# Attention kernel: value products of tiles 4 to 11 with v as the weights, and scores of the first tiles with two heads in two row halves

**Profiler page.** The page is one execution under the profiler, slowest core; times in us unless marked ns, Lnnn a source line. Parts: engine busy times, 40 slices in busy tenths (PEclk is TensorE's granted clock), DMA queues, the critical chain, the costliest instruction groups (busy, mean ns, idle before and its releaser), DMA issues.

```text
span 600.0 us, 8515 instructions
## 1 busy us (share of the span) xinstructions
PE 588.9 (98%) x2950; PEld 498.5 (83%) x2950; DVE 304.3 (51%) x716; ACT 244.7 (41%) x540; POOL 250.4 (42%) x246
## 2 busy tenths in 40 slices
PE   8899999999999999989999999999999999999997
PEld 7888888888888888878888887888888888888886
DVE  6689699577878997543220116862221323231012
ACT  4677575665657564424544445221111111111100
POOL 5853576868586776547667766200000000000000
PEclk9999999999999999999999999999999999999999
DMA  8751656466454623223554544210210112010001
GB/s 179 171 119 43 180 136 155 110 142 152 113 142 105 159 72 93 84 70 115 149 152 138 145 144 122 85 57 1 83 59 0 70 48 83 9 71 0 1 0 71
DMA packets 107836, 57.42 MB, mean 96 GB/s; under 512 B 54676, under 2 KB 96148, under 8 KB 107796
## 3 DMA queue, kind: packets, MB, share of 16 engines
q1 hardware_dynamic: 103280, 55.07, 34.5%
q10 hardware_dynamic: 4516, 1.84, 1.1%
HBM read 50.59 MB, written 9.44 MB: 100 GB/s over the span
## 4 chain that ended last, share of the span: by engine, by line
PE 91%; DVE 4%; ACT 2%; DMA 1%; issue 1%; POOL 1%; ACTq 0%; DVEq 0%
PE ps L749 27%; PE ps L750 27%; PE ps L751 27%; PE ps L851 5%; PE ps L816 2%; PE ps L829 1%; PE ps L771 1%; ACT probs L1155 1%; DMA k_raw<-in_k 1%; DVE probs L1428 1%; POOL w_lo_a L665 1%; DVE recip L1494 1%; DMA stage<-in_moe_w_ch 1%; DVE x L1701 0%; DVE qT_lo L1454 0%
## 5 line engine op out<-in xcount | busy, mean ns | idle before, releaser
L665 POOL TENSOR_TENSOR w_lo_a<-stage,w_hi_a 128x512 fp32r<-128x512 f32 x94 | 124.5, 1345 | 32.9 <-ACT w_hi_a L1106 32.2
L749 PE MATMUL ps<-xT_hi,w_hi_a 128*128 128x512 f32 (+1 forms) x240 | 93.7, 390 | 1.9 <-DVE hT_lo L1542 1.7
L1684 DVE SCALAR_TENSOR_TENSOR hT_lo<-ps,hT_hi 128x512 fp32r<-128x512 f32 x36 | 24.9, 692 | 137.3 <-ACT hT_hi L1292 137.3
L751 PE MATMUL ps<-xT_hi,w_lo_a 128*128 128x512 f32 (+1 forms) x240 | 93.4, 389 | 0.0
L750 PE MATMUL ps<-xT_lo,w_hi_a 128*128 128x512 f32 (+1 forms) x240 | 93.4, 389 | 0.0
L749 PE MATMUL ps<-w_hi_a,hT_hi 128*128 128x512 f32 x232 | 92.4, 398 | 0.0
L751 PE MATMUL ps<-w_hi_a,hT_lo 128*128 128x512 f32 x232 | 90.5, 390 | 0.0
L750 PE MATMUL ps<-w_lo_a,hT_hi 128*128 128x512 f32 x232 | 90.5, 390 | 0.0
L1292 ACT ACTIVATE hT_hi<-ps 128x512 fp32r<-128x512 f32 x36 | 21.5, 598 | 168.1 <-PE ps L751 168.1
L1446 DVE STREAM_TRANSPOSE probsT<-probs 32x256 f32<-32x256 f32 (+1 forms) x212 | 70.5, 333 | 8.4 <-ACT probs L1155 5.6
L1155 ACT ACTIVATE probs<-probs,neg_max 128x256 f32<-128x256 f32 (+1 forms) x96 | 46.4, 485 | 32.9 <-DVE neg_max L1428 32.8
(11 more groups left out here) (144 smaller groups left out, 1028.7 us busy)
## 6 DMA issues: line engine op xcount, KB each, us to landing
stage<-in_moe_w_ch SPq DMA_DIRECT2D x120, 256.0 KB, 2.9
vt<-in_v SPq DMA_DIRECT2D x12, 256.0 KB, 3.3
q_blk<-q_laid SPq DMA_DIRECT2D x12, 256.0 KB, 4.0
x_spill<-xc SPq DMA_DIRECT2D x12, 256.0 KB, 2.1
out<-x SPq DMA_DIRECT2D x12, 256.0 KB, 2.1
q_laid<-in_q SPq DMA_DIRECT2D x48, 32.0 KB, 2.7
k_laid<-in_k SPq DMA_DIRECT2D x48, 32.0 KB, 2.8
xc<-k_laid SPq DMA_DIRECT2D x12, 128.0 KB, 3.1
```

What stands on the lines that cost most here:

```text
L665: nc.gpsimd.tensor_tensor(w_lo(u), stage[:, u % 3, :], w_hi(u).bitcast(F32), ALU.subtract).then_inc(split, 1)
L749: pe.matmul(dst, a_hi, b_hi, start=first, stop=False)
L751: return pe.matmul(dst, a_lo, b_hi, start=False, stop=last)
L1684: V.scalar_tensor_tensor(hT_lo[:, f % 2, :], ps[:, H2_BANK + f % 2, :], 0.0, hT_hi[:, f % 2, :].bitcast(F32), ALU.max, ALU.subtract).then_ ...
```

**Timings so far.**

- median of 3 runs: 601.06 us (600.69 to 601.51)
- the profiled execution: 601.83 us, span 600.0 us
- PE busy: 588.9 us, 98%
- PE weight load busy: 498.5 us, 83%
- DVE busy: 304.3 us, 51%
- ACT busy: 244.7 us, 41%
- POOL busy: 250.4 us, 42%
- the chain that ended last: PE 91%, DVE 4%, ACT 2%

**Task.**

```python
scores = (q @ k.T) / 8 - slope[h] * dist           # keep: the first n_global keys and a causal window of n_local
scores = where(keep, scores, -1e9)
a = exp(scores - max(scores)); a = a / (sum(a) + 1e-9)
x = a @ v                                          # heads side by side: (2, 768, 512)
xn = (x - mean(x)) / sqrt(var(x) + 1e-6) * g_ln
x = x + maximum(xn @ w_ch1, 0) @ w_ch2             # 512 -> 2048 -> 512
u = x + (maximum(x.T @ w_tok1, 0) @ w_tok2).T      # over positions, 768 -> 256 -> 768
out = u + maximum(u @ w3, 0) @ w4                  # 512 -> 1536 -> 512
```

**Modification.** From tile 4 on, `values` takes v's 64 columns as the weights and the turned probabilities (128 columns) as the moving side, so that the output comes out turned, two heads in the two halves of the partitions. DVE turns it in 32x32 blocks, SP stores it to DRAM in four pieces, ACT loads it back as a tile and scales it head by head. The turn of x comes behind the first half of `outward1`, for most tiles a round later. For steps 0 to 19 q is stored once, without zeros, and the scores of two heads are 64-row matmuls that alternate between the halves of the rows and between two banks. Scores of a step now wait for the bias of the step before it, where they waited for that of two steps before.

```diff
+        def score_columns(g, a):
+            w = P if (g // PAIRS) % T == 0 else W
+            return ps[:, (0, S_BANK)[a], 0:w] if g <= ALONE else ps[:, S_BANK, a * w:(a + 1) * w]
...
-                kind, n = ("x", n - 1) if j == (2 if g < STEPS else 1) else ("", 0)
+                kind, n = ("x", n - 1) if j == (2 if n % CT == 0 else 3) else ("", 0)
...
+            def spill_out(n):
+                sp.wait_ge(o_turned, n - CT + 1)
+                strips = o_spill[n - CT].rearrange("(i r) (a b c) -> b r a i c", r=GLOB, a=KC, c=GLOB)
+                for b in range(LANES):
+                    sp.dma_start(strips[b], x[b * GLOB:(b + 1) * GLOB, n, :].rearrange("p (a i c) -> p a i c", a=KC, c=GLOB)
+                                 ).then_inc(o_spilled, 16)
...
-            for half in (qT_hi, qT_lo):
-                zeros = nc.gpsimd.memset(half[:, 1].rearrange("p b a c -> p (b a c)").bitcast(F32), 0.0)
-            zeros.then_inc(q_zeroed[1], 1)
...
+            def zero_other_heads(n):
+                pool.wait_ge(scores_ready, PAIRS * (n - 1))
+                pool.wait_ge(split, AHEAD)
...
-                last = g - 2 if g < ALONE else g - 1
-                if last >= 0:
-                    pe.wait_ge(biased, last + 1)
+                if g:
+                    pe.wait_ge(biased, g)
...
+                if g <= ALONE:
+                    for q_half, k_half_of, start, stop in ((qT_hi, kT_hi, True, False), (qT_hi, kT_lo, False, False),
+                                                           (qT_lo, kT_hi, False, True)):
+                        for a, rows in enumerate(heads):
+                            mm = pe.matmul(score_columns(g, a), q_half[rows, n % 2, pair, 0, :],
+                                           k_half_of[rows, n % 2, pair, keys], start=start, stop=stop)
...
+                if n >= CT:
+                    for j in range(2 - m, 2):
+                        tile = n - 1 + j
+                        for a in range(2):
+                            h = 2 * pair + a
+                            mm = pe.matmul(ps[a * D:(a + 1) * D, O_BANK, pair * P:(pair + 1) * P],
+                                           vt[:, tile % 3, h * D:(h + 1) * D], probsT[:, g % 2, 2 * a + j, :],
+                                           start=j == 2 - m, stop=j == 1)
+                    mm.then_inc(pv_done, 1)
+                    return
...
+                outward1(r - 1, range(CT // 2))
+                if g + 1 < STEPS:
+                    scores(g + 1)
                 if extra_of(g)[0] and g < STEPS + PAIRS:
...
-                outward1(r - 1, range(CT // 2))
-                if g + 1 < STEPS:
-                    scores(g + 1)
...
+                if n < T - 1:
+                    nc.scalar.copy(qT_hi[:, n % 2, :, 0, :], turned).then_inc(q_hi_ready, 1)
+                    return
...
+            def place_out(n):
+                act.wait_ge(o_spilled, 16 * LANES * (n - CT + 1))
+                act.dma_start(x[:, n, :], o_spill[n - CT]).then_inc(o_placed, 16)
+
+            def scale_out(n):
+                act.wait_ge(o_placed, 16 * (n - CT + 1))
+                act.wait_ge(recip_ready, n + 1)
+                for h in range(H):
+                    head = x[:, n, h * D:(h + 1) * D]
+                    c = nc.scalar.activation(head, head, ACT.Copy, scale=recip[:, n % 2, h:h + 1])
+                c.then_inc(x_ready, 1)
...
-                if r:
-                    extra(g)
+                if g % PAIRS == 1 and CT <= g // PAIRS - 1 < TT:
+                    place_out(g // PAIRS - 1)
...
+                if g % PAIRS == 1 and CT <= g // PAIRS - 1 < TT:
+                    scale_out(g // PAIRS - 1)
...
+                if r:
+                    extra(g)
...
-            for half in (qT_hi, qT_lo):
-                zeros = V.memset(half[:, 0].rearrange("p b a c -> p (b a c)").bitcast(F32), 0.0)
-            zeros.then_inc(q_zeroed[0], 1)
...
+                if n < T - 1:
+                    V.tensor_tensor(qT_lo[:, n % 2, :, 0, :], turned, qT_hi[:, n % 2, :, 0, :].bitcast(F32), ALU.subtract
+                                    ).then_inc(qT_ready, 1)
+                    return
...
+                if n >= CT:
+                    V.transpose(x[:, n, :], ps[:, O_BANK, :]).then_inc(o_turned, 1)
+                    return
...
+                    if g % PAIRS == 2 and CT <= g // PAIRS - 1 < TT:
+                        center_tile(g // PAIRS - 1)
```

More of the change, by code:

```diff
@@ L112, in build @@
         x_spill = nc.dram_tensor("x_spill", (CT, P // GLOB, GLOB, P // GLOB, P), F32, kind="Internal").ap()
+        o_spill = nc.dram_tensor("o_spill", (TT - CT, P, C), F32, kind="Internal").ap()
         dense_x = nc.dram_tensor("dense_x", (B, H, T, P, D), F32, kind="Internal").ap()
@@ L153, in build @@
         H2_BANK, X_BANK, MIX_BANK = 4, 6, 4
-        def s_bank(g):
-            return 0 if g < ALONE and g % 2 == 0 else S_BANK
+        def score_columns(g, a):
+            w = P if (g // PAIRS) % T == 0 else W
+            return ps[:, (0, S_BANK)[a], 0:w] if g <= ALONE else ps[:, S_BANK, a * w:(a + 1) * w]
         def t_bank(g):
-            return 1 if g < ALONE and g % 2 == 0 else T_BANK
+            return 1 if g < ALONE and g % 2 == 0 or g == ALONE else T_BANK
         def o_bank(n):
@@ L169, in e_bank @@
             return last_banks[g] if g in last_banks else (3, H_BANK)[alone_extras.index(g) % 2]
-        K_LATE_BANK = 0
+        K_LATE_BANK = T_BANK
         def slot_of(u):
@@ L231, in build @@
         k_blocks_loaded = sem("k_blocks_loaded")
-        q_zeroed = [sem(f"q_zeroed{i}") for i in range(2)]
         v_loaded = [sem(f"v_loaded{i}") for i in range(3)]
@@ L252, in build @@
         scores_ready = sem("scores_ready")
+        q_zeroed = sem("q_zeroed")
         biased = sem("biased")
@@ L260, in build @@
         recip_ready = sem("recip_ready")
+        o_turned = sem("o_turned")
+        o_spilled = sem("o_spilled")
+        o_placed = sem("o_placed")
         x_ready = sem("x_ready")
@@ L551, in unit_at @@
                 return min((g + 1) // 2, AHEAD) if g < ALONE else min(AHEAD + 2 * (g - ALONE), UNITS1)
+            def spill_out(n):
[4 more added lines that the diff above has]
+                                 ).then_inc(o_spilled, 16)
             for u in range(len(units)):
+                for n in range(CT, TT):
+                    if u == unit_at(PAIRS * (n + 1) + 1):
+                        spill_out(n)
                 for n in range(1, TT):
@@ L672, in relu_lo @@
                                         ).then_inc(h_lo_pooled, 1)
+            def zero_other_heads(n):
+                pool.wait_ge(scores_ready, PAIRS * (n - 1))
+                pool.wait_ge(split, AHEAD)
+                zeroed = 0
+                for a in range(2):
+                    for half in (qT_hi, qT_lo):
+                        nc.gpsimd.memset(half[(1 - a) * D:(2 - a) * D, n % 2, :, a, :].bitcast(F32), 0.0).then_inc(q_zeroed, 1)
+                        zeroed += 1
+                        pool.wait_ge(q_zeroed, zeroed)
             def window(n):
@@ L725, in _ @@
                     penalties(pen, dist_of_window, halves[0])
+                if g == PAIRS * (T - 2):
+                    zero_other_heads(T - 1)
                 if g % PAIRS == 0 and g // PAIRS + 1 < TT:
@@ L729, in _ @@
                     penalties(pen, dist_of_window, halves[1])
-                if g % PAIRS == 0 and PAIRS <= g <= STEPS:
+                if g % PAIRS == 0 and PAIRS <= g <= PAIRS * CT or g % PAIRS == 2 and PAIRS * (CT + 1) < g <= STEPS + 2:
                     replace_tile(g // PAIRS - 1)
@@ L802, in scores @@
                         pe.wait_ge(k_window, n)
-                last = g - 2 if g < ALONE else g - 1
-                if last >= 0:
-                    pe.wait_ge(biased, last + 1)
+                if g:
+                    pe.wait_ge(biased, g)
                 first = n % T == 0
                 w = P if first else W
[L809 to L814, removed]
+                heads = [slice(a * D, (a + 1) * D) for a in range(2)]
+                keys = slice(W - w, W)
+                if g <= ALONE:
[4 more added lines that the diff above has]
+                                           k_half_of[rows, n % 2, pair, keys], start=start, stop=stop)
+                elif n < T:
+                    for a in range(2):
+                        mm = three(pe, score_columns(g, a), qT_hi[:, n % 2, pair, a, :], qT_lo[:, n % 2, pair, a, :],
+                                   kT_hi[:, n % 2, pair, keys], kT_lo[:, n % 2, pair, keys], True, True)
+                else:
+                    for a in range(2):
                         for half in (qT_hi, qT_lo):
-                            mm = pe.matmul(ps[:, s_bank(g), a * w:(a + 1) * w], half[:, n % 2, pair, a, :],
-                                           k_half[a][:, n % 2, pair, W - w:W], start=half is qT_hi, stop=half is qT_lo)
```

(50 more changed lines are left out.)

**Estimate beforehand.** The prediction took TensorE to bound the kernel from about 60 us on, with VectorE as full in the steps that run alone. It summed 601 - 11 (values) - 5 (scores) + 4 (waits) = 589 us, range 582 to 598.

**After the run.** Change in run time: +3.4%.

The kernel after takes 622.06 us (median of 5, 620.08 to 623.04), the kernel before beside it 601.51 us. The ratio is 1.0344, with a 95% interval of 1.0328 to 1.0359: 20.7 us slower. 589 us was forecast.

The account below looks back on a forecast made before the run.

Parts of the forecast that it names:

- the waits that come back: Finished tiles' transpose, store, load and eight scalings, with late relus and x turned late at chunk borders: 4 us added.
- 1.5 us at each of two chunk borders: Turned x comes only half an `outward1`, six matmuls, before the hidden block that needs it: 1.5 us wait each.
- 1 us for the rest: Tiles away from the chunk borders: ScalarE's late relu can hold TensorE a little, 1 us in all.
- ScalarE's mean load: From 120 to 140 us ScalarE works 12.6 of 20 us; some 2.6 us free per round of about 7 us.
- The values: Value products of tiles 4 to 11: two heads side by side in different partition halves, 12.6 us if fully, 11 counted.
- the 25.2 us: Time of the 240 value records of tiles 4 to 11, at 0.105 us each.
- The scores: Two heads' score matmuls side by side and q stored once: 5 us saved, as VectorE's bias and the exponents stay.
- The 8.3 us at most: Upper limit of the scores' saving: 3 x 0.12 us in 16 steps and 3 x 0.21 in 4.
- The way to the slower side: Partition halves not side by side for float32, values give nothing, scores' gain lost behind VectorE's bias: 603 us; slower 0.09.
- The 1 us a tile: In the slower case, TensorE also waits about 1 us for each of the eight tiles.

**Why the prediction was wrong.**

**The main cause.** A finished tile of x now comes back to the MLP late and through two busy queues: VectorE's block transpose, SyncE's four stores, DMA, ScalarE's load, DMA, eight scalings. Splits of weights, relus, exponents and the turning of probabilities stand behind it in order, and TensorE, which had been full, waits for them. With the new value products in the change's order, but without scalings and trip, the kernel takes 598.7 us (0.9953 of the kernel before). With the scalings it takes 609.0 us (1.0146), with the trip's traffic as well 612.1 us (1.0197), with the waits for it 622.1 us (1.0344). So the way back costs 11.6 + 3.1 + 8.8 = 23.5 us. The new order of x costs another 6.4 us, and the gains were 9.2 us together, 1.8 us by the scores and 7.4 us by the values: 23.5 + 6.4 - 9.2 = 20.7 us slower. These are steps of one ladder of kernels, so they add up by construction, and each is uncertain by about 2 us.

**The price of the waits is the step that failed.** The prediction put 4 us on the waits that come back, 1.5 us at each of two chunk borders and 1 us for the rest. Way back and order cost 29.9 us. The kernel's own profile says about the same by another way: from 60 to 300 us TensorE's waits went from 1.9 to 24.5 us, and the lower clock cost about 5.7 us of work, 28.3 us in all. The reading behind the 4 us was ScalarE's mean load, 12.6 of 20 us. That mean says how much work fits in, not how long an engine that works in order may stand. The added work was sized rightly, 16.2 us for 64 scalings or 2.0 us a tile, but ScalarE also stood 12.2 us for the loads, VectorE 19.8 us for the scalings, and ScalarE's waits for one kind of weights rose from 6.4 to 25.5 us. VectorE has little room for that: it is busy for 18.5 of 20 us from 200 to 220 us in the kernel before.

**The chunk borders.** That only half an `outward1` lies between the turn of x and the hidden block that needs it was seen, but not that the high half of x had been moved behind the splits on ScalarE. In the kernel after, x behind the trip was 1.9 us late to be turned at the second border, and the hidden block then waited another 5.7 us. With the order alone, values and scaling as before, that border had a wait of 2.3 us, and the kernel took 1.0110 of the time before. Away from the borders the prediction had only 1 us for the rest of the tiles, and the order alone brought a wait of 3.3 us there: VectorE came late to the probabilities, behind k's pieces and small steps that took up to 1.2 us each beside a working GpSimd.

**The clock was not in the sum.** The kernel before ran at the full clock throughout. Once TensorE has longer waits, the clock can fall: it came to 0.50 for about 6 us behind a wait of 3.3 us with the order alone. For the whole change that cost about 5.7 us, more than the 4 us put on all waits. The Trainium skill, TensorE: Matmul & The Clock Gate, Why this matters for your kernels, names idle gaps of TensorE between bursts of matmuls as what drops it to half rate. These traces agree: in the kernel after the granted clock fell to 0.50 at the waits of 3.4 and 5.7 us. It also fell behind two waits of 0.9 and 1.9 us close together, at 174 us, and stayed at 1.00 from 200 to 240 us through several of up to 2.1 us. No rule for which wait is enough comes out of these runs.

**The values.** The prediction let two heads in the two halves of the output partitions run side by side also in float32. It was about right there: two steps' values take 1.02 us, before 1.73 us, though no run tells the overlap from the shorter load of narrower weights. The 11 us came out as 7.4 us. With 0.59 of the records' time left, where the full overlap would leave half, 10.3 us of the 25.2 us that it counted go, and the work behind each group takes 0.15 us longer, which the prediction left out. Over 12 pairs of steps and six short groups that is 2.7 us. The Trainium skill, TensorEngine Tiling (Array Packing), Tiling Modes, states that a change of the tiling mode drains the engine. The 0.15 us agree with that, but no run here isolates it.

**The scores.** 5 us were put on them and they gave 1.8 us (598.3 us for that half alone, 0.9970). The 8.3 us at most of TensorE time lie largely in a stage where VectorE is busy for 18.8 of 20 us, and there the chain goes through bias and exponents. In the profiles this half brings the first hidden block forward by 3.7 us, and only about half of that is left in the medians; where the rest goes stays open, and so does what waiting for the bias of the step before costs.

**The way to the slower side.** The prediction gave slower a chance of 0.09 and made it hang on the form giving nothing, 603 us. The form did give, and the time was slower all the same. The terms given for 603 us (nothing from the values, nothing left from the scores, 1 us of wait for each of eight tiles) add up to 609 us and not to 603 us. The 1 us a tile was the nearest that the prediction came to the price of the way back, 23.5 us or 2.9 us a tile; in its own sum that price was part of a term of 4 us.

**What stays open.** How the 11.6 us of the scalings divide between their 2.0 us a tile and their place behind the high halves of q and k: one scaling of a tile in place of eight took 1.0120 (1.0058 to 1.0183), against 1.0146. The place, with one short scaling in it, costs at least part of them, since the kernel with it was still 10.0 us slower than with none. Moving the scaling and the centering behind the other work of their rounds took 615.0 us (1.0230), so the place of the waits matters, but no place that was tried pays for the trip.

**What to carry to other kernels.**

When a change saves time on the full engine by putting a longer way on its helpers, write down what stands behind each new wait in each in-order queue, and when the full engine needs it; a helper's mean load does not show this. Price a longer wait of the full engine together with the stretch at half the clock that can follow it. A new layout is worth its gain only with its way back: here 7.4 us of faster products asked for 23.5 us of scaling, storing and loading.

**What the runs showed of the hardware.**

- Float32 matmuls with 64 columns of weights that write the two halves of the partitions in turn: 16 records of 128 columns in 1.02 us, 0.064 us each, where 64 columns under 128 columns of weights took 0.108 us each. Overlap of the halves is the likely reading; the narrower weights were not tried alone.
- The work behind such a group took 0.15 us longer (four transposes, 0.44 to 0.59 us).
- TensorE's granted clock fell to half behind a wait of 3.3 us and stayed there for about 6 us of full work. From 200 to 240 us of the kernel after it stayed full through waits of up to 2.1 us. One program's runs differed by 5 to 8 us with a mean clock of 0.994 or about 0.978.
- VectorE operations on 128x4 elements took 0.16 to 0.17 us while GpSimd stood still and 0.9 to 1.2 us while it worked, in one run with the order alone.
- A 64-column scaling on ScalarE takes 0.33 us in the trace and eight of them 2.0 us; the store in four pieces landed in 2.2 us and the load of 256 KB in 3.7 us.
